# Attention's slots on quarters of a step, and ten more blocks of weight sums made ahead of the pairs

## The edit

The slots of attention are laid at quarters of a step, no two at one place; TensorE takes them after two of the four columns of `output` or blocks of `hidden`. The other engines take those of quarters 0 to 2 where they took side 0, and those of quarter 3 where they took side 1. Of the 32 blocks of sums, 26 are now made by `make_sum`: 21 in the chunks of layer 1 and 5 in the chunk of layer 2. The other 6 are made in the pairs of layer 1, three a pair, each in a buffer of its own, at `s` = 2, 4 and 6. SyncE stores output blocks 0 to 3 of layer 2's weights before it waits for the stores of layer 1, and the last sums' stores come behind the output blocks.

```diff
         sum_raw = [stage[:, 2 * i:2 * i + 2, DM:] for i in range(2)]
-        SUMS = [(out_side, 0, n) for out_side in range(2) for n in range(NP)]
-        SUMS2 = [(out_side, 1, n) for out_side in range(2) for n in range(NP)]
+        ALL_SUMS = [(out_side, layer, n) for layer in range(2) for out_side in range(2) for n in range(NP)]
+        PER_PAIR = 3
+        SUMS, SUMS2 = ALL_SUMS[:-PER_PAIR * NPAIR1], ALL_SUMS[-PER_PAIR * NPAIR1:]
+        SUM_LOADS = [1 if out_side else 4 for out_side, layer, n in SUMS]
         SUM_STEP = [(c, f) for c in range(1, NS - 1) for f in range(2 if c == 1 else 0, NF)]
-        SUM_LOADS = [1 if out_side else 4 for out_side, layer, n in SUMS]
-        assert 2 * len(SUMS) + 4 <= len(SUM_STEP)
+        WITH_ATTENTION = min(len(SUM_STEP) // 2 - 2, len(SUMS))
+        LATER_STEP = [(NS, f) for f in range(NF)]
+        assert 2 * (len(SUMS) - WITH_ATTENTION) + 2 <= NF - 2
+        SUM_FROM = [SUM_STEP[2 * h:2 * h + 4] for h in range(WITH_ATTENTION)] + [
+            LATER_STEP[2 * h:2 * h + 4] for h in range(len(SUMS) - WITH_ATTENTION)]
 
         def sum2_rows(h):
-            return stage[:, h % NP % 3, :]
+            return stage[:, h % PER_PAIR, :]
 
         def sum2_high(h):
-            return stage[:, 3, :].bitcast(F32R) if h % 2 else sum_hi[:]
+            return stage[:, 3, :].bitcast(F32R) if h % PER_PAIR == 1 else sum_hi[:]
 
         def sum2_stores(h):
 
-            return 2 * DMA * sum(g % NP % 3 == h % NP % 3 for g in range(h + 1))
+            return 2 * DMA * (h // PER_PAIR + 1)
 
         def sum2_loads(h):
 
-            return DMA * sum(1 if SUMS2[g][0] else 4 for g in range(h + 1) if g % NP % 3 == h % NP % 3)
+            return DMA * sum(1 if SUMS2[g][0] else 4 for g in range(h + 1) if g % PER_PAIR == h % PER_PAIR)
 
         def sum_at(c, f, late):
 
-            at = SUM_STEP.index((c, f)) - late if (c, f) in SUM_STEP else -1
-            return at // 2 if at >= 0 and at % 2 == 0 and at // 2 < len(SUMS) else None
+            for h, steps in enumerate(SUM_FROM):
+                if steps[late] == (c, f):
+                    return h
+            return None
 
         def load_place(n):
...
             return stat[:, par, i, :].unsqueeze(2).to_broadcast([QT, GRP, SP_])
 
-        SLOT_RATIO = min(1.25, (2 * NF * NS - 8 - 26) / (SLOTS - 28))
-        SLOT_AT = [s if s < 3 else s - 1 if s < 28 else 26 + int((s - 27) * SLOT_RATIO) for s in range(SLOTS)]
+        SLOT_AT = [2 * s + 1 if s < 3 else 2 * s - 1 for s in range(28)]
+        for s in range(28, SLOTS):
+            SLOT_AT.append(SLOT_AT[-1] + (1 if s % 3 == 0 and s // 3 % 3 else 2))
+        assert SLOT_AT[-1] < 4 * NF * NS - 4
+
+        def quarter_slots(c, f, quarter):
+
+            return [s for s in range(SLOTS) if SLOT_AT[s] == 4 * (NF * c.off + f) + quarter]
 
         def chunk_slots(c, f, side):
 
-            at = 2 * NF * c.off + 2 * f + side
-            return [s for s in range(SLOTS) if SLOT_AT[s] == at]
+            return [s for quarter in ((3,) if side else (0, 1, 2)) for s in quarter_slots(c, f, quarter)]
 
         def second_weights(f):
...
                         sp.wait_ge(y_stored[m], DMA)
                 if h >= 2:
                     sp.wait_ge(sum_stored[h % 2], 3 * DMA * (h // 2))
+                if h == WITH_ATTENTION:
+                    sp.wait_ge(w_ready, 2 * NF - 3)
                 into, done = sum_raw[h % 2], sum_loaded[h % 2]
                 if out_side:
...
                 out_side, layer, n = SUMS2[h]
-                at = h % NP % 3
-                if h % NP < 3:
-                    sp.wait_ge(y_stored[at], DMA * (NS + 1 + h // NP))
-                else:
-                    sp.wait_ge(sum2_stored[at], sum2_stores(h - 3))
+                at = h % PER_PAIR
+                sp.wait_ge(y_stored[at], DMA * (NS + 1 + h // PER_PAIR))
+                if h == 0:
+                    for i in range(2):
+                        sp.wait_ge(sum_stored[i], 3 * DMA * len(range(i, len(SUMS), 2)))
                 if out_side:
                     rows = w_out2.rearrange("(n i p) d -> n p i d", i=2, p=P)[n]
                     sp.dma_start(sum2_rows(h).rearrange("p (i d) -> p i d", i=2), rows).then_inc(sum2_loaded[at], DMA)
...
             def pair(p, more):
                 sums = LAYER[p] == 0
                 if sums:
-                    load_sum2(NP * p)
-                    load_sum2(NP * p + 1)
+                    load_sum2(PER_PAIR * p)
                 for s in range(2, NP):
                     load_ops1(p, s)
-                    if sums:
-                        if s >= 3:
-                            store_sum2(NP * p + s - 3)
-                        load_sum2(NP * p + s)
+                    if sums and s in (3, 5):
+                        load_sum2(PER_PAIR * p + s // 2)
+                    if sums and s in (5, 7):
+                        store_sum2(PER_PAIR * p + (s - 5) // 2)
                 load_ops2(p, 0)
-                if sums:
-                    store_sum2(NP * p + NP - 3)
                 load_ops2(p, 1)
                 if sums:
-                    store_sum2(NP * p + NP - 2)
+                    store_sum2(PER_PAIR * p + 2)
                 if more:
                     load_raw(False, p + 1)
                 for k in range(NPROD):
                     if k + 2 < NPROD:
                         load_ops2(p, k + 2)
-                        if sums and k == 0:
-                            store_sum2(NP * p + NP - 1)
                     elif more:
                         load_ops1(p + 1, k + 2 - NPROD)
...
             for n in range(5, NP):
                 sp.wait_ge(w_ready, NF - 3 + min(2 * n + 2, NF))
                 store_in_blocks(1, n, in2_stored[n])
-            for m in range(MT):
-                sp.wait_ge(y_stored[m], DMA * NS)
-            sp.wait_ge(blocks1_stored, 8 * DMA * NP)
-            load_ops1(0, 0)
+            for h in range(WITH_ATTENTION, min(WITH_ATTENTION + 2, len(SUMS))):
+                load_sum(h)
             for n in range(NP):
                 store_out_blocks(1, n, out2_stored)
+                if n == 3:
+                    for m in range(MT):
+                        sp.wait_ge(y_stored[m], DMA * NS)
+                    sp.wait_ge(blocks1_stored, 8 * DMA * NP)
+                    load_ops1(0, 0)
+            for h in range(WITH_ATTENTION, len(SUMS)):
+                store_sum(h)
+                if h + 2 < len(SUMS):
+                    load_sum(h + 2)
             sp.wait_ge(h_ready, (NS + 1) * NF)
             load_ops1(0, 1)
             store_out(At(NS))
...
                 act.wait_ge(sum2_done, 4 * (h + 1))
                 if h == 0:
                     act.wait_ge(sum_stored[(len(SUMS) - 1) % 2], 3 * DMA * ((len(SUMS) + 1) // 2))
-                if h % NP == 1:
-                    act.wait_ge(y_stored[3], DMA * (NS + 1 + h // NP))
-                if h >= 2:
-                    act.wait_ge(sum2_stored[(h - 2) % NP % 3], sum2_stores(h - 2))
+                if h % PER_PAIR == 1:
+                    act.wait_ge(y_stored[3], DMA * (NS + 1 + h // PER_PAIR))
+                elif h:
+                    last = h - 1 if h % PER_PAIR == 0 else h - 2
+                    act.wait_ge(sum2_stored[last % PER_PAIR], sum2_stores(last))
                 nc.scalar.copy(sum2_high(h), sum2_rows(h)).then_inc(sum2_hi_done, 1)
 
             def op_high(first, p, o):
...
                 if g:
                     act.wait_ge(h22_ready, g)
                 nc.scalar.copy(u3_t[:], bank[0]).then_inc(u3_copied, 1)
-                if LAYER[p] == 0 and s < NP - 1:
-                    sum2_round(NP * p + s)
+                if LAYER[p] == 0 and s in (2, 4, 6):
+                    sum2_round(PER_PAIR * p + s // 2 - 1)
 
             def ring_high(p, k, sp):
...
                 act.wait_ge(ring_used, used2(p, k, 3))
                 act.wait_ge(y_stored[i], DMA * (NS + 1 + p))
                 if LAYER[p] == 0:
-                    last = NP * p + {0: NP - 2, 1: NP - 1, 2: NP - 3, 3: NP - 1}[i]
-                    act.wait_ge(sum2_stored[last % NP % 3], sum2_stores(last))
+                    last = PER_PAIR * p + (i if i < PER_PAIR else 1)
+                    act.wait_ge(sum2_stored[last % PER_PAIR], sum2_stores(last))
                 nc.scalar.copy(into, out_banks[ORDER2[k]]).then_inc(signal, 1)
 
             def pair(p, more):
...
                     s3(p, s // 2 - 1)
                 if s in EARLY:
                     ring_low(p, 0, EARLY.index(s))
+                    if LAYER[p] == 0:
+                        sum2_low(PER_PAIR * p + EARLY.index(s))
                 if LAYER[p]:
                     bend(g, 0, g_tile(2 * s, 0))
                 if p == 0 and s == 0:
                     take_out(At(NS))
                 h21(p, s)
-                if LAYER[p] == 0 and s < NP - 1:
-                    sum2_low(NP * p + s)
 
             def pair(p, more):
                 g = NP * p + NP - 1
...
```

(48 more changed lines are left out.)

## What the kernel has to compute

```python
B, H, S, D = (8, 8, 576, 64)           # q, k, v, float32
k_p = k.reshape(B, H, 72, 8, D).mean(axis=3)
v_p = v.reshape(B, H, 72, 8, D).mean(axis=3)
attn = softmax(q @ k_p.T / sqrt(D))    # the sum + 1e-9
x = (attn @ v_p) -> (4608, 512)
h = maximum(x @ w_in, 0);   y = h * h @ w_out             # w_in 512 x 2048, w_out 2048 x 512
h = y @ w_in2
g = where(h >= 1, h, where(h <= -1, 0, (h + 1) ** 2 / 4))
out = g @ w_out2
```

## Where the time went without the edit

| what | value |
|---|---|
| timed runs, median | 1719.14 us |
| the profiled execution's own time | 1716.8 us |
| its span | 1714.7 us |
| TensorE busy | 1645.0 us (96%) |
| VectorE, ScalarE, GpSimd busy | 1022.0, 893.8, 343.9 us |
| mean granted TensorE clock | 0.987 |
| DMA, mean over the span | 206 GB/s |
| TensorE idle before the products of L1735 | 39.3 us |
| the longest of these waits | 7.7 us |
| granted clock and TensorE busy, 740 to 760 us | 0.83, 15.70 us |
| granted clock and TensorE busy, 680 to 700 us | 1.00, 20.00 us |

### One profiled run, no edit

One profiled execution on the slowest core, in us unless ns is written; L12 is line 12 of the kernel. 1 busy time (PEld: TensorE's weight loads), 2 busy tenths in 40 slices (PEclk: granted clock), 3 DMA queues, 4 the chain that ended last, 5 costly groups with the idle time before them and its releaser, 6 DMA issues.

```text
span 1714.7 us, 23749 instructions
## 1 busy us (share of the span) xinstructions
PE 1645.0 (96%) x9142; PEld 1380.1 (80%) x9142; DVE 1022.0 (60%) x1299; ACT 893.8 (52%) x1387; POOL 343.9 (20%) x383
## 2 busy tenths in 40 slices
PE   9999999999999999977998899999999999999998
PEld 7877777777777778856786678889988998998898
DVE  6664555444433564433683458568856966795684
ACT  5444334444334454445563665575567457655743
POOL 5443565666333310022002210000000000000000
PEclk9999999999999999999999999999999999999999
DMA  7564677768334667168956897557565665756563
GB/s 172 150 167 135 202 219 235 237 191 283 119 93 136 211 201 270 43 213 265 311 195 235 272 304 267 208 180 262 202 214 204 252 215 178 264 179 232 198 208 137
DMA packets 214960, 353.96 MB, mean 206 GB/s; under 512 B 46912, under 2 KB 157504, under 8 KB 197952
## 3 DMA queue, kind: packets, MB, share of 16 engines
q1 hardware_dynamic: 214848, 352.44, 62.1%
HBM read 261.10 MB, written 91.29 MB: 206 GB/s over the span
## 4 chain that ended last, share of the span: by engine, by line
PE 88%; DMA 5%; DVE 2%; ACT 2%; SPq 1%; POOL 1%; issue 1%; ACTq 0%; DVEq 0%; POOLq 0%
PE ps_y L1685 15%; PE ps_h L1643 15%; PE ps_y L1735 11%; PE ps_y L1777 8%; PE ps_a L1777 8%; PE ps_a L1735 6%; PE ps_h L1735 5%; PE ps_a L1783 4%; PE ps_y L1783 4%; DMA w_in_ops<-stage 3%; PE ps_h L1777 3%; PE ps_a L1593 2%; PE ps_a L1617 2%; PE ps_a L1630 2%; PE ps_h L1783 1%; DMA w_out_ops<-stage 1%
## 5 line engine op out<-in xcount | busy, mean ns | idle before, releaser
L1643 PE MATMUL ps_h<-xc,w_hi 128*128 128x512 f32 x752 | 240.2, 400 | 0.0
L1735 PE MATMUL ps_y<-w_hi,xc 128*128 128x512 f32 x672 | 223.2, 396 | 14.1 <-DVE g_late L1342 14.1
L1685 PE MATMUL ps_y<-g_hl,w_hi 128*128 128x512 f32 x640 | 208.7, 407 | 0.4 <-DVE g_hl L1277 0.4
L1271 DVE TENSOR_TENSOR sq_f<-act_f 128x512 f32<-128x512 f32 x80 | 67.4, 843 | 194.7 <-ACT act_f L985 194.7
L1643 PEld LDWEIGHTS ps_h<-xc,w_hi 128*128 128x128 f32 x752 | 135.6, 188 | 35.2 <-issue 10.5
L1735 PEld LDWEIGHTS ps_y<-w_hi,xc 128*128 128x128 f32 x672 | 128.5, 191 | 43.3 <-issue 16.4
L1643 PE MATMUL ps_h<-xc,w_lo 128*128 128x512 f32 x376 | 147.4, 392 | 0.0
L1092 ACT CAST ring<-g_early 128x1024 fp32r<-128x1024 f32 x96 | 100.4, 1046 | 90.1 <-PE ps_a L1777 28.1
L1685 PEld LDWEIGHTS ps_y<-g_hl,w_hi 128*128 128x128 f32 x640 | 116.7, 191 | 32.3 <-issue 11.3
L1777 PE MATMUL ps_a<-xc,ring 128*128 128x256 f32 x1152 | 137.8, 280 | 0.0
L1777 PEld LDWEIGHTS ps_a<-xc,ring 128*128 128x128 f32 x1152 | 136.9, 188 | 0.7
(11 more groups left out here) (170 smaller groups left out, 3076.6 us busy)
## 6 DMA issues: line engine op xcount, KB each, us to landing
xc<-w_out_ops SPq DMA_DIRECT2D x84, 1024.0 KB, 5.1
xc<-w_in_ops SPq DMA_DIRECT2D x48, 1536.0 KB, 7.1
xc<-w_in_ops SPq DMA_DIRECT2D x48, 256.0 KB, 7.6
stage<-in_moe_w_in SPq DMA_DIRECT2D x32, 256.0 KB, 3.7
stage<-in_moe_w_out SPq DMA_DIRECT2D x32, 256.0 KB, 4.8
xc<-attn_out_hl SPq DMA_DIRECT2D x16, 512.0 KB, 4.5
stage<-in_moe_w_in SPq DMA_DIRECT2D x64, 128.0 KB, 2.4
stage<-in_moe_w_out SPq DMA_DIRECT2D x16, 512.0 KB, 4.2
```

The source lines that it names most:

```text
L1271: nc.vector.tensor_tensor(sq_f[:, f % 2, :], act_f[:, f % 2, :], act_f[:, f % 2, :], ALU.mult).then_inc(square_done, 1)
L1643: mm = nc.tensor.matmul(ps_h[:, f % 2, :], left[:, f, kd * P:(kd + 1) * P], xc[:, buf, right, kd, :], start=(kd == 0 and n == 0), stop=(kd ...
L1685: mm = nc.tensor.matmul(ps_y[:, m, :], left, right, start=(f == 0 and n == 0), stop=(f == NF - 1 and n == 2))
L1735: mm = nc.tensor.matmul(bank, lhs, rhs[:, at, 0:DM], start=(not more and j == 0 and i == 0), stop=(j == 1 and i == 2), skip_group_check=True)
```

## A guess before measuring

The prediction took TensorE to bound the kernel, busy for 1645.0 of 1714.7 us. Its terms, 23 + 44 - 10 = 57 us, took 1719 to 1662 us; it predicted 1660 us, between 1642 and 1678 us.

## Timing with the edit

Change in run time: -2.4%.

| | before | after |
|---|---|---|
| timed runs, median | 1718.91 us | 1678.05 us (1673.65 to 1678.48) |
| ratio of the times | | 0.9756, 95% interval 0.9739 to 0.9773 |
| the profiled execution's own time | 1716.8 us | 1678.48 us |
| its span | 1714.7 us | 1676.4 us |
| TensorE busy | 1645.0 us | 1635.5 us |

What follows compares the result with a forecast made beforehand.

Steps and rivals of the forecast that it cites:

- The pairs: In layer 1's two pairs, about 48 us is lost against layer 2's; three rounds with own buffers bring back 44 us.
- Attention: In the chunks, 17 softmax waits of 23.5 us, read as doubled slots, vanish: 20 us, and 3 us of clock.
- The layer-2 chunk: Five moved rounds fall there; ScalarE waits for block 21's store behind output blocks' stores, TensorE runs dry: 10 us charged.
- The way in which the change could have lost: Ten moved rounds each hold TensorE 7.7 us: 77 us against 67 us gained, 1729 us; chance of slower 0.03.

## Looking back

### Why the direction and the pairs came as forecast, and attention's share did not

The kernel became 41 us faster (1718.9 to 1678.1 us, ratio 0.9756) because the work on blocks of sums no longer holds TensorE in the two pairs of layer 1: three blocks each in place of eight, each in a buffer of its own, the first only at `s` = 2. The pairs became 53.8 us shorter. 57 us were forecast in all, and the time lies at the upper end of the stated range. It lies there with some luck: the pairs gave 10 us more than forecast and attention 25 us less. With the pairs as forecast it would have been about 1688 us. The sum's three terms went like this.

**The pairs: 44 us forecast, 54 us measured; right in kind, too small.** The forecast said that ScalarE rounds eight blocks a pair, each behind the store of the one two before. That holds for a part. In the kernel before seven stores of about 10 us stood on the chain that ends last, and issuing the stores one `s` sooner, with all eight blocks in place, took the kernel to 1694.0 us, 25 us less. But the longest wait of each pair, 7.7 and 7.6 us, which the forecast named as its worst, was at the first block, for rows still being loaded and summed. In the second pair it was still there with the stores sooner. At twelve further blocks it was then the rounding and the low part, with no store ahead of them, that held TensorE, 0.86 us each. In the changed kernel none of these waits is left. The second pair went from 179.3 to 154.65 us, just under a layer-2 pair's 155.1 us, so nothing of the loss stayed, where the forecast left 4 us. The first pair gained more than the second, 29.1 us, and the forecast had put both at 24 us. Putting the ten blocks' DMA bytes back without their roundings made the kernel 13 us slower (1691.0 us), 6.6 us of it in the first pair and 3.9 us in the second. So the order of the work held the pairs more than the bytes did.

**Attention: 23 us forecast, nothing gained (layer 1's chunks took 2.3 us more, which is not clear of noise). This is the step that failed.** The forecast read each of the 17 waits (23.5 us) as a doubled slot, that is, two pieces of the softmax laid at one place. That fits: with the slots back at half steps the same four groups of waits were there again. It then took the waits as gone because slots no longer shared a place, and did not ask what VectorE does between two slots. With quarters, a slot of scores can fall just behind the first six matmuls of a step, and there VectorE has the low part of a sum first in its order. That part waits for ScalarE's rounding, and ScalarE for GpSimd, which pools keys and values before it sums. TensorE then waited 13 times for the shifted scores, 21.8 us. Putting VectorE's low part behind the slot removed 18.1 us of these waits, kept the clock at 1.00 from 200 to 600 us where it had been 0.98 to 0.99, and took the kernel to 1652.8 us. The same move with the old half-step slots took it only to 1675.8 us, so the quarters are worth 23 us once VectorE is free and nothing before. The 16 blocks that had always been in the chunks cause most of it: the old kernel with quarters alone took 1718.35 us, 0.9993 of its time, with 18.4 us of such waits.

The Trainium skill, "SBUF — State Buffer", section "Who interferes with whom", says that a VectorE instruction with two inputs in SBUF contends with a GpSimd instruction that reads SBUF, and that the later of them waits out the other. The trace agrees as far as durations go: the squaring of 128x512, with both inputs in SBUF, has a median of 693 ns and a longest of 1628 ns, and took 1.28 us at 302.37 us while GpSimd summed. No run here shows what this contention adds to the waits; 18.1 of the 21.8 us went by order alone.

**The layer-2 chunk: 10 us forecast, 13 us measured; right in kind.** ScalarE's rounding of the second of five blocks waited for the first block's store, which SyncE issued at 682.6 us behind 32 stores of output blocks. ScalarE stood 12.5 us and TensorE 11.0 us, and the granted clock from 680 to 700 us was 0.74; the forecast had charged the wait and not the clock after it. It had them run dry about 7 to 10 us earlier (TensorE near 678 us, where it was 685 us) and gave no time for the store's landing, so the size of the charge was a guess that came out near. With that store issued 12 us sooner the kernel took 1670.8 us, 7 us less, and it left 3.8 us of wait; with one more step of room for the rounding as well, no such wait was left.

The way in which the change could have lost, ten moved rounds at 7.7 us each, did not come about: one of the ten held TensorE in the layer-2 chunk, and those in layer 1's chunks held attention for at most 2.5 us each. With the low part behind the slot, the store sooner and the roundings one step later, the kernel takes 1639.9 us, 0.9541 of the kernel before.

### What to carry to other kernels

When a slot is moved to a finer place, read on each engine what stands ahead of it there, down to the engine that engine waits for: a gap on the bottleneck's own line is room only if the others are free in it. Put work that waits for a slow producer (here GpSimd's sums and a store's landing) behind what the bottleneck needs next, in every in-order engine that carries both. A store that stands last in the queue's order comes late even when it lands soon after its issue (here 6.7 us after), so issue stores in the order in which somebody waits for them. Read the longest wait of a stretch by itself: here it stood at the first block, and its cause was not that of the waits behind it.

### What the runs showed of the hardware

Short waits cost more than their own length here. An edit that took away 18.1 us of waits of at most 2.5 us each made the kernel 25 us faster, and the mean granted clock from 200 to 600 us rose from between 0.98 and 0.99 to 1.00. And the bytes themselves cost little here: at 336 GB/s and a DMA share of 0.93 (900 to 1010 us) TensorE lost 3.9 us of 158.5 us in the second pair, and at 313 GB/s and a share of 0.88 (740 to 830 us) the first pair lost 6.6 us of 167.4 us.
